# Attention stage reordered, unit weights split over more steps, and copies moved ahead in the ELU stage

**Trace summary.** One profiled execution on the slowest core, in us unless ns is written; L12 is line 12 of the kernel. 1 busy time (PEld: TensorE's weight loads), 2 busy tenths in 40 slices (PEclk: granted clock), 3 DMA queues, 4 the chain that ended last, 5 costly groups with the idle time before them and its releaser, 6 DMA issues.

```text
span 1662.5 us, 26804 instructions
## 1 busy us (share of the span) xinstructions
PE 1623.5 (98%) x10392; PEld 1541.8 (93%) x10392; DVE 1220.9 (73%) x1469; ACT 834.9 (50%) x1315; POOL 184.8 (11%) x185
## 2 busy tenths in 40 slices
PE   7999999999999999999999999999999899999999
PEld 5778999999999999999999999999998788888887
DVE  5768888886688754777777676776765887888876
ACT  7765555554455543444444453554553544444443
POOL 7654222220122000000000000000000000000000
PEclk9999999999999999999999999999999999999999
DMA  8994688879687557553333754433449744444442
GB/s 291 309 329 163 226 290 300 289 269 353 229 302 292 184 184 257 210 221 137 135 131 135 280 224 143 148 119 129 143 176 331 254 132 130 127 127 127 128 131 81
DMA packets 189757, 339.40 MB, mean 204 GB/s; under 512 B 14528, under 2 KB 132288, under 8 KB 189632
## 3 DMA queue, kind: packets, MB, share of 16 engines
q1 hardware_dynamic: 183520, 320.92, 55.3%
q10 hardware_dynamic: 6112, 16.78, 2.8%
HBM read 191.89 MB, written 145.75 MB: 203 GB/s over the span
## 4 chain that ended last, share of the span: by engine, by line
PE 74%; DVE 6%; DMA 4%; ACT 4%; issue 3%; SPq 1%; POOL 0%; ACTq 0%; DVEq 0%; POOLq 0%
PE pair L915 38%; PE pair L948 16%; PE pair L979 14%; PE pair L981 7%; DMA u_elu<-e 3%; DVE e L1599 1%; DVE s L1468 1%; ACT e L1236 1%; DVE ring L1392 1%; ACT e L1302 1%; DMA raw<-u_elu 1%; ACT e L1295 1%; DMA weight_items<-out_w 0%; DMA weight_items<-out_x 0%; ACT s L1257 0%
## 5 line engine op out<-in xcount | busy, mean ns | idle before, releaser
L915 PE MATMUL pair<-ring,wreg 128*128 128x384 f32 x5040 | 881.8, 335 | 11.0 <-ACT s L1257 2.3
L915 PEld LDWEIGHTS pair<-ring,wreg 128*128 128x128 f32 x5040 | 873.0, 188 | 18.9 <-ACT s L1257 4.2
L979 PE MATMUL pair<-wreg,ring 128*128 128x512 f32 x1008 | 357.6, 400 | 2.9 <-ACT s L1317 1.9
L1468 DVE TENSOR_TENSOR s<-s,pair 128x768 f32<-128x768 f32 (+1 forms) x216 | 190.6, 882 | 132.9 <-PE pair L915 102.2
L981 PE MATMUL pair<-wreg,ring 128*128 128x256 f32 x1008 | 283.7, 281 | 0.0
L948 PE MATMUL pair<-ring,wreg 128*128 128x384 f32 x1512 | 262.2, 334 | 0.0
L948 PEld LDWEIGHTS pair<-ring,wreg 128*128 128x128 f32 x1512 | 262.1, 188 | 0.0
L979 PEld LDWEIGHTS pair<-wreg,ring 128*128 128x128 f32 x1008 | 190.1, 189 | 50.7 <-ACT s L1317 2.2
L1392 DVE TENSOR_TENSOR ring<-raw,ring 128x1024 fp32r<-128x1024 f32 (+1 forms) x162 | 180.4, 1132 | 73.1 <-ACT ring L1112 57.9
L981 PEld LDWEIGHTS pair<-wreg,ring 128*128 128x128 f32 x1008 | 191.2, 190 | 0.0
L1236 ACT ACTIVATE e<-e 128x768 f32<-128x768 f32 x72 | 61.0, 847 | 179.4 <-DVE e L1599 179.4
(11 more groups left out here) (113 smaller groups left out, 1583.7 us busy)
## 6 DMA issues: line engine op xcount, KB each, us to landing
wreg<-weight_items SPq DMA_DIRECT2D x70, 512.0 KB, 6.6
raw<-u_elu SPq DMA_DIRECT2D x34, 1024.0 KB, 7.0
u_gated<-ub SPq DMA_DIRECT2D x144, 192.0 KB, 3.1
weight_items<-out_w SPq DMA_DIRECT2D x50, 512.0 KB, 4.9
weight_items<-out_x SPq DMA_DIRECT2D x48, 512.0 KB, 5.0
x_raw<-x_attention SPq DMA_DIRECT2D x48, 384.0 KB, 5.3
wreg<-weight_items ACTq DMA_DIRECT2D x28, 512.0 KB, 7.4
raw_k<-u_gated SPq DMA_DIRECT2D x6, 2304.0 KB, 8.3
```

What stands on the lines that cost most here:

```text
L915: mm = pe.matmul(dst[:, g, 0:NT], w[:, a, cols], ring[:, slot, b, kt, :], start=(i in STARTS and kt == a == b == 0), stop=(kt == 1 and a = ...
L979: pe.matmul(dst[:, 0, :], s[:, 0, 2 * c + kt, :], w[:, :, cols], start=(i in STARTS and c == kt == 0), stop=False, skip_group_check=True)
L1468: dve.tensor_tensor(acc, acc, pp, ALU.add).then_inc(s_comb, 1)
```

**Old kernel.**

| what | value |
|---|---|
| time, median of 3 (lowest to highest) | 1661.48 us (1658.79 to 1665.53) |
| the profiled execution: its own time, its span | 1664.77 us, 1662.5 us |
| mean granted TensorE clock | 0.996 of full speed |
| busy over the span: PE, DVE, ACT, POOL | 98%, 73%, 50%, 11% |
| 20 to 30 us: PE, DVE, ACT, POOL busy; clock | 9.60, 7.33, 9.68, 8.04 us of 10; 1.00 |
| 30 to 40 us: PE, DVE, ACT, POOL busy; clock | 8.49, 7.06, 8.06, 9.22 us of 10; 0.83 |
| 110 to 120 us: PE, DVE, ACT, POOL busy; clock | 8.15, 8.52, 5.25, 6.12 us of 10; 0.83 |
| 160 to 200 us: PE, DVE, ACT, POOL busy; clock | 40.00, 32.72, 23.43, 11.41 us of 40; 1.00 |

**Reference program.**

```python
def _attn_ref(q, k, v, g_norm):
    kv = np.einsum('bhsd,bhse->bhde', k, v)
    out = np.einsum('bhsd,bhde->bhse', q, kv)
    rms = np.sqrt(np.mean(out * out, axis=-1, keepdims=True) + 1e-06)
    return (out / rms * g_norm).astype(np.float32)

def _moe_ref(x, w_gate, w_val, w_out):      # 4608 x 512, 1536 hidden
    gate = 1.0 / (1.0 + np.exp(-(x @ w_gate)))
    val = x @ w_val
    return (gate * val @ w_out).astype(np.float32)

def _moe2_ref(x, w_in, w_out):              # 4608 x 512, 2048 hidden
    h = x @ w_in
    g = np.where(h > 0.0, h, np.exp(np.minimum(h, 0.0)) - 1.0)
    return (g @ w_out).astype(np.float32)
```

**Modification.**

- Loads: the first four pairs of q, k and v are issued first, then weight chunk 0, then the two halves of the norm's weight; chunk 1 is issued behind step 4. The loads of the first activations come three steps sooner.
- VectorE in attention: the reciprocal of a batch moves from the end of one step to the next step, behind the copy of kv; the low parts of weights and activations come behind it and ahead of the squares' low part and the scaling. From step 32 on, the activations' low parts stay at the end of the step.
- The 14 weight items of the first two chunks, of which two were split ahead of step 0 and twelve in steps 0 to 17, are split in steps 3 to 20 on ScalarE and 4 to 21 on VectorE, none in a batch's RMS or reciprocal step. GpSimd's weight sums are spread over steps 3 to 16.
- ELU stage: in all units ScalarE copies P6 ahead of the first exponential. At the transition to the last stage, its copy of P1 moves ahead of the last unit's exponential, two sums move, and two buffers shift by 512 bytes.

```diff
@@ -187,8 +187,8 @@
                 ("s1b", [P, 2, NT], F32, 69 * KIB),
                 ("s5b", [P, 2, NT], F32, 72 * KIB),
                 ("s2b", [P, 2, NT], F32, 75 * KIB),
-                ("e0_3", [P, 2, NT], F32, 88 * KIB + 512),
-                ("e1_3", [P, 2, NT], F32, 91 * KIB + 512),
+                ("e0_3", [P, 2, NT], F32, 89 * KIB),
+                ("e1_3", [P, 2, NT], F32, 92 * KIB),
             ])
         with ExitStack() as stack:
             ring4, raw4_0, sum_4, raw4_1, s1_4, s2_4, s5_4, c21_4 = view(stack, [
@@ -403,6 +403,7 @@
         block = ctx.enter_context(nc.Block())
 
         LO, LM, LB = 1, 2, 7
+        EARLY_ITEMS = [(c, i) for c in range(2) for i in range(ITEMS)]
 
 
 
@@ -586,15 +587,16 @@
                     sp.dma_start(rows[STRIPS[strip]], src[m * HALF_:(m + 1) * HALF_, 0, :]).then_inc(
                         s_st[NAMES.index(c)], 16)
 
+            for p in range(QR):
+                load_pair(p)
+            load_chunk(0)
             sp.dma_start(g_col[0:D, :], g_norm.rearrange("(d a) -> d a", a=1)).then_inc(s_g, 16)
             sp.dma_start(g_col[D:P, :], g_norm.rearrange("(d a) -> d a", a=1)).then_inc(s_g, 16)
-            load_chunk(0)
-            for p in range(QR):
-                load_pair(p)
-            load_chunk(1)
-            X_PIECE = {18: 0, 20: 1, 22: 2, 24: 3}
+            X_PIECE = {15: 0, 17: 1, 19: 2, 21: 3}
             for p in range(PAIRS + LB):
                 step(p)
+                if p == 4:
+                    load_chunk(1)
                 if p in X_PIECE:
                     if X_PIECE[p] == 0:
                         for m in range(RING):
@@ -799,13 +801,12 @@
                     pool.tensor_tensor(r_lo[:, b % 2, :], rinv[:, :], r_hi[:, b % 2, :].bitcast(F32),
                                        ALU.subtract).then_inc(s_rlo, 1)
 
-            weight_sums(0)
+            SUM_PART = {3: (0, 0), 4: (0, 1), 5: (0, 2), 7: (0, 3), 9: (1, 0), 11: (1, 1), 12: (1, 2), 16: (1, 3)}
             for p in range(PAIRS + LM + 2):
                 step(p)
-                if 4 <= p < 7:
-                    weight_sums(1, (p - 4,))
-                if p == 9:
-                    weight_sums(1, (3,))
+                if p in SUM_PART:
+                    c, part = SUM_PART[p]
+                    weight_sums(c, (part,))
             for c in range(2, CHUNKS):
                 weight_sums(c)
 
@@ -1273,18 +1274,18 @@
                     load_out_items(BUF3[j], (P1,))
                 fill3(n, 0)
                 fill3(n, 1)
-                if j == UNITS3 - 1:
-                    copy_p6()
+                copy_p6()
                 exp(n, 0, e0)
                 fill3(n, 2)
-                if j < UNITS3 - 1:
-                    copy_p6()
-                fill3(n, 3)
+                if n < FIRST4 - 1:
+                    fill3(n, 3)
                 act.wait_ge(s_prod, prod(n, P5))
                 act.wait_ge(s_st[1], 16 * (n - 1))
                 act.activation(part["22"][:, :, :], PB[:, :, 0:NT], ACT.Copy).then_inc(s_snap, 1)
                 if last:
                     load_out_items(BUF3[j], (P5,))
+                if n == FIRST4 - 1:
+                    fill3(n, 3)
                 fill3(n, 4)
                 exp(n, 1, e1)
                 fill3(n, 5)
@@ -1301,6 +1302,11 @@
                 act.wait_ge(s_neg, n - FIRST3 + 1)
                 act.activation(e_3[1][:, :, :], e_3[1][:, :, :], ACT.Exp, scale=-1.0).then_inc(s_exp, 1)
 
+            def copy_out_p1(n):
+
+                act.wait_ge(s_prod, prod(n, P1))
+                act.activation(s1_4[:, :, :], wide(PA[n % 2]), ACT.Copy).then_inc(s_snap, 1)
+
             def out_unit(n):
 
                 vis = n - FIRST4
@@ -1309,15 +1315,15 @@
                         act.wait_ge(s_prod, prod(n - 1, P4))
                         act.wait_ge(s_st[3], out_stored(n - 1))
                         act.activation(c21_4[:, :, :], wide(PA[(n - 1) % 2]), ACT.Copy).then_inc(s_c21[3], 1)
-                    if i - 1 == P1:
-                        act.wait_ge(s_prod, prod(n, P1))
+                    if i - 1 == P1 and vis > 0:
                         act.wait_ge(s_st[0], out_stored(n))
+                        copy_out_p1(n)
+                    if i - 1 == P6:
+                        act.wait_ge(s_prod, prod(n, P6))
                         if vis == 0:
                             act.wait_ge(s_e, comb(n - 1 - FIRST3, "12"))
-                        act.activation(s1_4[:, :, :], wide(PA[n % 2]), ACT.Copy).then_inc(s_snap, 1)
-                    if i - 1 == P6:
-                        act.wait_ge(s_prod, prod(n, P6))
-                        act.wait_ge(s_st[2], out_stored(n))
+                        else:
+                            act.wait_ge(s_st[2], out_stored(n))
                         act.activation(s2_4[:, :, :], wide(PA[n % 2]), ACT.Copy).then_inc(s_snap, 1)
                     if i - 1 == P5:
                         act.wait_ge(s_prod, prod(n, P5))
@@ -1333,10 +1339,7 @@
             act.activation(sum_w[:, :, :], sum_f[:, :, :], ACT.Copy).then_inc(s_cast, 1)
             act.activation(spread_w[:, :, :, :], spread_f[:, :, :, :], ACT.Copy).then_inc(s_cast, 1)
             act.wait_ge(s_cast, 2)
-            split_weight(0, P1)
-            split_weight(0, P2)
-            EARLY = {0: (0, P6), 1: (0, P5), 2: (0, P7), 3: (0, P3), 4: (0, P4), 6: (1, P1), 7: (1, P2), 9: (1, P6),
-                     11: (1, P5), 13: (1, P7), 15: (1, P3), 17: (1, P4)}
+            EARLY = dict(zip((3, 4, 6, 7, 8, 10, 11, 12, 14, 15, 16, 18, 19, 20), EARLY_ITEMS))
             for p in range(PAIRS + LB):
                 step(p)
                 if p in EARLY:
@@ -1346,7 +1349,7 @@
                     copy_p1(0)
                 if p == PAIRS + 3:
                     copy_p6(0)
-                for i in {PAIRS - 4: (P1,), PAIRS - 3: (P2,), PAIRS: (P6,), PAIRS + 1: (P5,), PAIRS + 2: (P7,),
+                for i in {PAIRS - 5: (P1,), PAIRS - 4: (P2,), PAIRS: (P6,), PAIRS + 1: (P5,), PAIRS + 2: (P7,),
                           PAIRS + 3: (P3,), PAIRS + 4: (P4,)}.get(p, ()):
                     split_x1(0, i)
             first_unit()
@@ -1357,6 +1360,7 @@
             end_mid()
             for n in range(FIRST3, FIRST4):
                 elu_unit(n)
+            copy_out_p1(FIRST4)
             exp_c21(FIRST4 - 1)
             for n in range(FIRST4, UNITS):
                 out_unit(n)
@@ -1373,20 +1377,32 @@
                     dve.wait_ge(s_kv_ps, p + 1)
                     for c in range(2):
                         dve.tensor_copy(kv[c * D:(c + 1) * D, p % 2, 0, :], KV[0]).then_inc(s_kv_sb[0], 1)
+                if valid(p, LM + 1) and ends_batch(p - LM - 1):
+                    b = (p - LM - 1) // NP
+                    dve.wait_ge(s_rms, b + 1)
+                    wait_count(dve, s_rlo, b)
+                    dve.reciprocal(rinv[:, :], rms[:, :]).then_inc(s_rinv, 1)
+                if p in EARLY:
+                    split_weight(*EARLY[p])
+                if p in SUM_AT:
+                    sum_x(1, 0, SUMS[SUM_AT.index(p)])
+                if p < PAIRS:
+                    for i in X_ITEMS.get(p, ()):
+                        split_x1(0, i)
                 if valid(p, LO):
                     low_squares(dve, p - LO, 0)
                 if valid(p, LB):
                     n = p - LB
+                    if n == 0:
+                        dve.wait_ge(s_g, 32)
                     for c in range(2):
                         dve.wait_ge(s_rb, 2 * n + c + 1)
                         x = o[:, n % RING, strips_of(c)]
                         dve.scalar_tensor_tensor(out=x, in0=x, scalar=g_col[:, 0:1], in1=RB[c][:, 0:WIDTH[c]],
                                                  op0=ALU.mult, op1=ALU.mult).then_inc(s_x, 1)
-                if valid(p, LM) and ends_batch(p - LM):
-                    b = (p - LM) // NP
-                    dve.wait_ge(s_rms, b + 1)
-                    wait_count(dve, s_rlo, b)
-                    dve.reciprocal(rinv[:, :], rms[:, :]).then_inc(s_rinv, 1)
+                if p >= PAIRS:
+                    for i in X_ITEMS.get(p, ()):
+                        split_x1(0, i)
 
             def low(dst, src, hi):
                 dve.tensor_tensor(dst, src, hi.bitcast(F32), ALU.subtract).then_inc(s_lo, 1)
@@ -1575,9 +1591,8 @@
                         sum_u2(0, "S2")
                     if 2 <= i < 6:
                         split_u2(0, i - 2)
-                    if i == 3:
+                    if i == 4:
                         sum_u2(0, "S1")
-                    if i == 4:
                         sum_u2(0, "S4")
                 if j == 1 and vis + 1 < NS and i in (0, 2, 3, 5):
                     sum_x(3, vis + 1, SUMS[(0, 2, 3, 5).index(i)])
@@ -1638,7 +1653,7 @@
                 for i in range(ITEMS):
                     if i - 1 == P2:
                         combine(n, "11", s1_4[:, :, :], wide(PC))
```

(18 more changed lines are left out.)

**Forecast.** TensorE was taken to bound the span from about 150 us, and in attention the loop from TensorE to the kv copies and back. 2 + 8 + 3.5 + 1.5 = 15 us off 1661.5 gave 1646 us, range 1637 to 1656.

**Outcome.** The changed kernel takes 1650.47 us (median of 4, 1649.15 to 1652.24) against 1661.53 us for the kernel before. By these medians it is 11 us or 0.7% faster. The profiled executions have spans of 1650.0 and 1662.5 us. The one of before was itself 3 us over its median, so the two traces differ by 12.5 us, a little more than the medians.

A forecast was written before the change was run, and what follows sets the result against it.

The forecast's parts named there:

- The reciprocal costs 8 us less: Attention: with VectorE's reciprocal behind the next kv copy, TensorE no longer idles for that copy; 8 us less.
- The bound on that term: Attention: seven batches have a kv copy behind the reciprocal, 1.85 us of TensorE idling each, so at most 13 us less.
- The start gives 2 us: Start: with q's load issued first, ScalarE's constants, done at 7.41 us, limit the first PSUM copy; 2 us less.
- The P6 copy gives 3.5 us: ELU stage: the waits for the P6 copy are 4.2 us, of which 3.5 us is gained back.
- The copy at the stage's end gives 1.5 us: End of the ELU stage: the copy there is another 1.9 us, of which 1.5 us is gained.
- The other side: Attention: VectorE delays the squares, hence TensorE, by about 0.6 us in each of 30 steps, 18 us in all: 1664 us.
- this tail only moves earlier: End of attention: it is full of VectorE work and only moves earlier; no size of its own.

**Why the prediction was right or wrong.**

The prediction said 1646 us, 15 us faster, with a range of 1637 to 1656 us and 0.78 for faster by over 0.5%. The kernel took 1650.47 us, 11 us or 0.7% faster by the medians (13 us by the ratio). Direction and range held, and the gain was overestimated by 2 to 4 us. That is partly luck: of the four terms one failed, two were too small, and one isn't seen, and the errors made up for each other.

The main cause of the gain is two things of about equal size. In the ELU stage, ScalarE copies the product P6 out of PSUM ahead of the first exponential, and TensorE no longer waits for that copy: that edit alone made ten of the stage's twelve units 5.7 us shorter and the kernel 4.3 us faster (1.8 to 6.8). And attention ends sooner: with its part of the change alone the kernel was 6.3 us faster (4.0 to 8.8). Of that the trace shows 3.4 us at the start, where the first kv copy came at 8.59 instead of 11.94 us, and 2.3 us in four late steps, where VectorE's work for the first activations no longer stands ahead of a kv copy. The two parts of attention were not run by themselves, so their shares are read from the traces.

- **"The reciprocal costs 8 us less."** This step failed. Its mechanism was half right: ahead of the kv copy the reciprocal did hold up TensorE, 7.7 us of waits in all, and with it behind the copy those waits are gone. But the prediction looked at VectorE's order alone. ScalarE's rounding of the reciprocal stands ahead of the next step's copies, so the 2.15 us showed up as ScalarE's idle time (1.72 us in one step; 9.3 us in all against 2.6 before). With the reciprocal put back alone, attention ended at the same time (130.0 and 130.1 us) and the kernel took 1653.05 us, 2.6 us more by the medians. With the rounding moved too, behind the next q copy, the batches of four steps that nothing else disturbed took 14.7 to 15.0 us instead of 14.8 to 15.7. What was left were ScalarE's waits for stores, which rose from 3.2 to 8.9 us (5.6 with the reciprocal put back) as the scaling of a pair came later in the step: a store had one step to land, and one of 7.2 us held ScalarE up for 3.3 us. With a ninth buffer as well every batch took 14.3 to 14.8 us and attention ended 7.1 us sooner in the trace; the kernel took 1647.55 us. By the times, the changed kernel and those with either or both of these edits can't be told apart (ratios 0.9921, 0.9927, 0.9923 and 0.9910, each 0.0015 to 0.0019 either way).
- **The bound on that term.** The 13 us (seven times 1.85 us) took a wait from late in attention, where a sum for the activations (0.89 us) stood ahead of the kv copy too, for a typical one. TensorE's six waits for that copy summed to 7.7 us. The better bound is TensorE's own pace: 3.54 us a step, 14.2 us a batch, against about 15.5 us, so 9 us over seven batches by this estimate.
- **"The start gives 2 us."** Right mechanism, too small: 3.4 to 5.1 us. ScalarE's first q copy did come 2.5 us sooner, limited by its constants. But TensorE didn't wait for that copy before it multiplied k by v, so the loop was 4.3 us ahead.
- **"The P6 copy gives 3.5 us."** Right mechanism, too small: 5.3 us over the stage, 5.7 us in its first ten units. It was read from the matmuls' waits, 4.2 us in 13 waits. The weight loads that stand ahead of those matmuls waited 8.4 us in the same places, and 2.8 us came back as later waits for the P1 copy.
- **"The copy at the stage's end gives 1.5 us."** Not seen. TensorE still waited 1.48 us for the same copy, now behind ScalarE's last work for the ELU units, where it had waited 1.93 us; and a kernel with the old order there waited 1.30 us.
- **The other side.** Late squares, 0.6 us in each of 30 steps, did not come: TensorE's matmuls waited 1.9 us in all for the squares' low part. What slowed attention was on ScalarE.
- **What no term held.** With the new order four of the late steps, in which VectorE prepares the first activations, took 14.0 to 15.4 us, and 17.0 us with the old one at the full clock. The prediction said that this tail only moves earlier.

**What to carry to other kernels.**

When an operation moves behind another on one engine, follow its result to the next engine: if the consumer stands ahead of the same critical copies there, the wait only changes engines. Before sizing a gain, find the pace of the bounding engine without waits and take the difference to the present pace as the bound. And before a trace is held against a theory, read it batch by batch with the clock beside it: with the rounding of the reciprocal moved too, attention ended no sooner in the trace than with the change as it is, but one slow store and one stretch at half the clock had hidden what the other batches gained.

**What the runs showed of the hardware.**

A bubble of TensorE is seen at different sizes in its two rows. In ten units of the ELU stage, all at full clock, an edit took away 5.8 us of waits at the weight loads and 2.6 us at the matmuls, and the time fell by 5.7 us.

A store's time to land varies under load. The stores of attention's output, 288 KB each, took 2.1 to 7.2 us, 3.3 in the median, in the kernel whose rounding of the reciprocal was moved too. In each of the eight traces the slowest of them took 4.9 to 7.2 us and was issued between 68 and 94 us.

TensorE's granted clock fell to half in seven stretches of 3.4 us, in five of the eight traces, while TensorE still had work; each began as an idle time of TensorE of 1.6 to 2.5 us ended or just behind it. One of 6.8 us followed several shorter idle times. Idle times as long stayed without a fall elsewhere, 1.85 and 2.15 us in the kernel with the P6 copy alone and 2.55 us in the changed kernel with the reciprocal put back, so these runs give no rule.

VectorE and GpSimd slow each other down. In the kernel before, GpSimd's low part of the squares took 1.59 us instead of its usual 0.87 where it began together with a VectorE operation on two SBUF tensors:

```profile
112.01 0.89 DVE L1423 TENSOR_TENSOR x_raw<-x_raw 128x768 f32<-128x768 f32 x1
112.02 1.59 POOL L426 TENSOR_TENSOR sq_lo<-sq,sq_hi 128x320 fp32r<-128x320 f32 x1
```

In the kernel after, the low parts of the weights stand where GpSimd works, and two squarings took 1.74 us instead of 1.33. VectorE lost too: the low part took 1.26 us there, beside a GpSimd sum that had begun at 55.02 us, and 0.69 us at 63.23 us, where GpSimd was idle:

```profile
55.59 1.26 DVE L1413 TENSOR_TENSOR wreg<-raw_w,wreg 128x512 fp32r<-128x512 f32 x1
...
56.26 1.74 POOL L796 TENSOR_TENSOR sq<-o 128x256 f32<-128x256 f32 x2
...
59.16 1.33 POOL L796 TENSOR_TENSOR sq<-o 128x256 f32<-128x256 f32 x2
...
63.23 0.69 DVE L1413 TENSOR_TENSOR wreg<-raw_w,wreg 128x512 fp32r<-128x512 f32 x1
```

The Trainium skill says, in "SBUF — State Buffer", section "Who interferes with whom", that a VectorE instruction with two SBUF inputs contends with a GpSimd instruction that reads SBUF. The traces agree: both VectorE operations above that ran beside GpSimd are of that kind, and 0.7 and 0.4 us were lost on GpSimd.
